# A fused kernel of attention, feed-forward and soft experts: its feed-forward stage in 48 units of 512 tokens instead of 64 of 384

### What does this kernel compute?

```python
h = x @ w_in                      # 1536 x 512 @ 512 x 2048
h2 = h * h
h3 = h2 * h
P = a[0] + a[1] * h + a[2] * h2 + a[3] * h3
Q = 1.0 + np.abs(b[0]) * np.abs(h) + np.abs(b[1]) * h2
g = P / (Q + 1e-06)
return (g @ w_out)                # 2048 x 512
```

### What was edited?

Units of 512 tokens (`TW`), three chunks (`NTC`), so 48 units of 12 + 12 matmuls, each of 512 columns. `xh` and `xl` of all tokens are made once, in the first units, and kept. h is not copied: VectorE reads it in its PSUM bank, and frees the bank after its third step on it (`p3_done`). Q is made as 1 + |h (|b0| + |b1||h|)|. The reciprocal, and its product with P, stay in two PSUM banks (`rbank`), so four banks are left for `x2` instead of six, and each group must be emptied before the next one starts there. ScalarE gets one more Abs in `rough`; POOL loses its three steps of the function and gets `g_lo` and `w_lo`. `gn` keeps its sign, so `x2` is subtracted.

```diff
-    NU = NPH * NCH * FP
+    NU = NPH * NTC * FP
-    GR = 4
+    GR = 3
...
-            x2bank = [bank[2:5], bank[5:8]]
+            x2bank = bank[2:6]
+            rbank = bank[6:8]
...
                 def from_h(n):
                     act.wait_ge(h_ready, n + 1)
                     if n >= 2:
                         act.wait_ge(w_done, n - 1)
-                    act.activation(ha[:, n % 2, :], hbank[n % 2][:, 0:HALF], ACT.Abs).then_inc(a_done, 1)
...
+                    act.activation(ha[:, n % 2, :], hbank[n % 2][:, :], ACT.Abs, scale=coef[:, 5:6])
                     if n >= 3:
-                        act.wait_ge(t3_done, n - 2)
-                    act.copy(hc[:, n % 3, :], hbank[n % 2][:, 0:HALF]).then_inc(h_taken, 1)
+                        act.wait_ge(pr_done, n - 2)
+                    act.activation(hp[:, n % 3, :], hbank[n % 2][:, :], ACT.Identity, bias=coef[:, 2:3],
+                                   scale=coef[:, 3:4]).then_inc(p1_done, 1)
                 def rough(n):
                     act.wait_ge(w_done, n + 1)
+                    act.activation(hw[:, n % 3, :], hw[:, n % 3, :], ACT.Abs).then_inc(wa_done, 1)
+                    act.wait_ge(wa_done, n + 1)
                     if n >= 2:
-                        act.wait_ge(r1_done, n - 1)
-                    act.activation(hr[:, n % 2, :], hw[:, n % 3, :], ACT.Ln, bias=qconst[:, 0:1]).then_inc(ln_done, 1)
+                        act.wait_ge(g_done, n - 1)
+                    act.activation(rbank[n % 2][:, :], hw[:, n % 3, :], ACT.Ln, bias=qconst[:, 0:1]).then_inc(ln_done, 1)
                     act.wait_ge(ln_done, n + 1)
-                    act.activation(hr[:, n % 2, :], hr[:, n % 2, :], ACT.Exp, scale=-1.0).then_inc(r_done, 1)
+                    act.activation(rbank[n % 2][:, :], rbank[n % 2][:, :], ACT.Exp, scale=-1.0).then_inc(r_done, 1)
...
+                for n in range(NU + 2):
+                    for F in split_at(n) if n < NU else []:
+                        w_lo(F)
+                    if 1 <= n < NTC:
+                        x_lo(n)
+                    if n >= 2:
+                        g_lo(n - 2)
...
             @block.vector
             def _(dve):
+                def from_h(n):
+                    dve.wait_ge(p1_done, n + 1)
+                    if n >= 3:
+                        dve.wait_ge(e_done, n - 2)
+                    dve.scalar_tensor_tensor(out=hw[:, n % 3, :], in0=ha[:, n % 2, :], scalar=absb[:, 0:1],
+                                             in1=hbank[n % 2][:, :], op0=ALU.add, op1=ALU.mult).then_inc(w_done, 1)
+                    dve.tensor_tensor(hp[:, n % 3, :], hp[:, n % 3, :], hbank[n % 2][:, :], ALU.mult).then_inc(p2_done, 1)
+                    dve.wait_ge(p2_done, n + 1)
+                    dve.scalar_tensor_tensor(out=hp[:, n % 3, :], in0=hp[:, n % 3, :], scalar=coef[:, 1:2],
+                                             in1=hbank[n % 2][:, :], op0=ALU.add, op1=ALU.mult).then_inc(p3_done, 1)
                 def to_g(n):
                     dve.wait_ge(r_done, n + 1)
-                    dve.scalar_tensor_tensor(out=he[:, :], in0=hw[:, n % 3, :], scalar=qconst[:, 0:1], in1=hr[:, n % 2, :],
+                    dve.scalar_tensor_tensor(out=he[:, :], in0=hw[:, n % 3, :], scalar=qconst[:, 0:1], in1=rbank[n % 2][:, :],
                                              op0=ALU.add, op1=ALU.mult).then_inc(e_done, 1)
...
+                    dve.wait_ge(p3_done, n + 1)
+                    dve.scalar_tensor_tensor(out=rbank[n % 2][:, :], in0=hp[:, n % 3, :], scalar=coef[:, 0:1],
+                                             in1=rbank[n % 2][:, :], op0=ALU.add, op1=ALU.mult).then_inc(pr_done, 1)
...
+                    dve.scalar_tensor_tensor(out=gn[:, n % 2, :], in0=he[:, :], scalar=2.0, in1=rbank[n % 2][:, :],
+                                             op0=ALU.subtract, op1=ALU.mult).then_inc(g_done, 1)
...
+                for n in range(NU + LAG + 1):
+                    G, j = divmod(n - LAG - FP, FP)
+                    if j == 0 and 0 <= G < NPH * NTC:
+                        for tt in range(TT):
+                            x2_part(G, tt)
+                    if n < NU:
+                        from_h(n)
                     if 1 <= n < NU + 1:
                         to_g(n - 1)
...
                 def products2(n):
                     G, ph, c, j, F = flat(n)
                     pe.wait_ge(gl_done, n + 1)
-                    if j == 0 and G >= 2:
-                        pe.wait_ge(x2_taken, TH * (G - 1))
-                    for tt in range(TH):
+                    for tt in range(TT):
+                        if j == 0 and G >= 1:
+                            pe.wait_ge(x2_taken, TT * (G - 1) + tt + 1)
```

More of the change, by code:

```diff
@@ L45, in clustered_attention_rational_ffn_soft_moe @@
     NCH = B * S // HALF
-    NTILE = B * S // P
+    NTOK = B * S
+    NTILE = NTOK // P
+    TW = 512
+    NTC = NTOK // TW
+    TT = TW // P
     FT = FF // P
@@ L131, in clustered_attention_rational_ffn_soft_moe @@
         x2 = sb("x2", [P, NTILE, DM])
-        wea = sb("wea", [P, NEARLY, KD * F2])
+        we0 = sb("we0", [P, KD * F2])
         ffn = ExitStack()
@@ L799, in _ @@
                     if F == FP + RAWR - 1:
-                        for L in range(NEARLY):
-                            load_ew(sp, L)
+                        load_ew(sp, 0)
+                        sp.wait_ge(xl_done, KD * NTC)
+                        load_ew(sp, 1)
             @block.scalar
@@ L812, in w_hi, with x_hi @@
                     act.copy(wh[:, F % WR, :, :], wraw[:, F % RAWR, :, :]).then_inc(wh_done, 1)
[L814 to L819, removed]
+                def x_hi(c):
+                    for kd in range(KD):
+                        act.copy(xh[:, kd, c * TW:(c + 1) * TW], x[:, kd, c * TW:(c + 1) * TW]).then_inc(xh_done, 1)
                 def from_h(n):
@@ L846, in g_hi @@
                         act.wait_ge(g_used, n - GR + 1)
-                    act.activation(gh[:, n % GR, :], gn[:, n % 2, :], ACT.Copy, scale=-1.0).then_inc(gh_done, 1)
-                x_hi(0, range(KD))
-                for n in range(NU + LAG):
+                    act.copy(gh[:, n % GR, :], gn[:, n % 2, :]).then_inc(gh_done, 1)
+                x_hi(0)
+                for n in range(NU + 2):
                     for F in split_at(n) if n < NU else []:
                         w_hi(F)
[L853 to L858, removed]
@@ L872, in _, with w_lo @@
[L872 to L888, removed]
+                def w_lo(F):
+                    pool.wait_ge(wh_done, F + 1)
+                    slot_free(pool, F)
+                    pool.tensor_tensor(wl[:, F % WR, :, :], wraw[:, F % RAWR, :, :], wh[:, F % WR, :, :].bitcast(F32),
+                                       ALU.subtract).then_inc(wl_done, 1)
@@ new lines, in x_lo, with g_lo @@
+                def x_lo(c):
+                    for kd in range(KD):
+                        pool.wait_ge(xh_done, KD * c + kd + 1)
+                        pool.tensor_tensor(xl[:, kd, c * TW:(c + 1) * TW], x[:, kd, c * TW:(c + 1) * TW],
+                                           xh[:, kd, c * TW:(c + 1) * TW].bitcast(F32), ALU.subtract).then_inc(xl_done, 1)
+                def g_lo(n):
+                    pool.wait_ge(gh_done, n + 1)
+                    if n >= GR:
+                        pool.wait_ge(g_used, n - GR + 1)
+                    pool.tensor_tensor(gl[:, n % GR, :], gn[:, n % 2, :], gh[:, n % GR, :].bitcast(F32),
+                                       ALU.subtract).then_inc(gl_done, 1)
@@ L915, in g_lo @@
[L915 to L921 removed]
+                    dve.wait_ge(pr_done, n + 1)
@@ L927, in x2_part @@
-                    if G < NCH:
-                        dve.tensor_copy(dst, src).then_inc(x2_taken, 1)
-                    else:
-                        dve.tensor_tensor(dst, src, dst, ALU.add).then_inc(x2_taken, 1)
-                for n in range(NU + LAG + TH + 1):
-                    for F in split_at(n) if n < NU else []:
-                        w_lo(F)
-                    if 2 <= n < NU + 2:
-                        g_lo(n - 2)
+                    src = x2bank[tt][:, :]
+                    dst = x2[:, (G % NTC) * TT + tt, :]
@@ new lines, in x2_part, with first_x_lo @@
+                    if G < NTC:
+                        dve.tensor_scalar(dst, src, -1.0, None, ALU.mult).then_inc(x2_taken, 1)
+                    else:
+                        dve.tensor_tensor(dst, dst, src, ALU.subtract).then_inc(x2_taken, 1)
+                def first_x_lo():
+                    for kd in range(KD):
+                        dve.wait_ge(xh_done, kd + 1)
+                        dve.tensor_tensor(xl[:, kd, 0:TW], x[:, kd, 0:TW], xh[:, kd, 0:TW].bitcast(F32),
+                                          ALU.subtract).then_inc(xl_done, 1)
@@ L982, in _ @@
             def _(sp):
-                for L in range(NEARLY, len(EW)):
+                for L in range(2, len(EW)):
```

(5 more changed lines are left out.)

124 lines of the change are left out of this document (46 added, 78 removed).

### What did one profiled run look like?

One profiled execution on the slowest core, in us unless ns is written; L12 is line 12 of the kernel. 1 busy time (PEld: TensorE's weight loads), 2 busy tenths in 40 slices (PEclk: granted clock), 3 DMA queues, 4 the chain that ended last, 5 costly groups with the idle time before them and its releaser, 6 DMA issues. The chain is left out here.

```text
span 840.2 us, 9537 instructions
## 1 busy us (share of the span) xinstructions
PE 642.5 (76%) x3077; PEld 429.6 (51%) x3077; DVE 573.4 (68%) x775; ACT 396.8 (47%) x818; POOL 450.8 (54%) x346
## 2 busy tenths in 40 slices
PE   3569989999899888487777778676877777668555
PEld 1326445555454443476666667565666666543111
DVE  2546666766767645688889998988989888842002
ACT  4105546455464346555655565656556555421002
POOL 2106667666575400687787877777877776400000
PEclk9999999999999999799999999999999999799887
DMA  8857354353341000250001000000100000078994
GB/s 198 207 132 196 86 129 106 83 147 79 86 112 40 1 1 0 76 225 26 25 1 50 2 26 25 26 26 0 51 0 1 1 1 1 0 301 313 389 387 162
DMA packets 64370, 78.11 MB, mean 93 GB/s; under 512 B 30688, under 2 KB 41024, under 8 KB 64320
## 3 DMA queue, kind: packets, MB, share of 16 engines
q1 hardware_dynamic: 64320, 77.50, 30.7%
HBM read 51.48 MB, written 3.15 MB: 65 GB/s over the span
## 5 line engine op out<-in xcount | busy, mean ns | idle before, releaser
L593 ACT ACTIVATE pr<-bank 128x384 f32<-128x384 f32 x192 | 89.3, 489 | 137.8 <-PE bank L498 136.2
L707 DVE TENSOR_REDUCE pmax<-bank 128x1 f32<-128x384 f32 x192 | 104.2, 555 | 67.4 <-PE bank L475 66.9
L967 PE MATMUL bank<-wh,gl 128*128 128x512 f32 x192 | 84.8, 442 | 73.0 <-DVE gl L919 73.0
L386 POOL TENSOR_TENSOR psm<-pr,psm 128x768 f32<-128x768 f32 x52 | 98.2, 1889 | 44.1 <-ACT pr L593 43.1
L956 PE MATMUL bank<-xh,wl 128*128 128x384 f32 x256 | 90.1, 352 | 30.0 <-POOL xl L869 16.0
L847 ACT ACTIVATE gh<-gn 128x384 fp32r<-128x384 f32 x64 | 33.5, 523 | 164.0 <-DVE gn L912 164.0
L869 POOL TENSOR_TENSOR xl<-x,xh 128x384 fp32r<-128x384 f32 x64 | 86.0, 1355 | 41.4 <-ACT xh L819 41.4
L498 PE MATMUL bank<-ops 128*128 128x384 f32 x384 | 104.6, 371 | 0.2 <-DMA ops<-mrow 0.2
L876 POOL TENSOR_SCALAR hu<-ha,absb 128x384 f32<-128x384 f32 x64 | 54.6, 853 | 87.3 <-ACT ha L826 87.3
L475 PE MATMUL bank<-ops 128*128 128x384 f32 x192 | 78.2, 417 | 23.9 <-DVE pmax L707 13.8
L498 PEld LDWEIGHTS bank<-ops 128*128 128x128 f32 x384 | 65.1, 193 | 54.6 <-issue 44.4
(11 more groups left out here) (159 smaller groups left out, 1116.2 us busy)
## 6 DMA issues: line engine op xcount, KB each, us to landing
web<-in_moe_w_dram SPq DMA_DIRECT2D x40, 512.0 KB, 11.3
wea<-in_moe_w_dram SPq DMA_DIRECT2D x24, 512.0 KB, 8.7
ops<-hi SPq DMA_DIRECT2D x48, 192.0 KB, 3.3
wraw<-in_moe_w_in_dram SPq DMA_DIRECT2D x16, 256.0 KB, 2.8
wraw<-in_moe_w_out_dram SPq DMA_DIRECT2D x16, 256.0 KB, 3.0
kqn<-in_k_dram SPq DMA_DIRECT2D x16, 192.0 KB, 3.2
kqn<-in_q_dram SPq DMA_DIRECT2D x16, 192.0 KB, 3.7
ops<-hi SPq DMA_DIRECT2D x32, 96.0 KB, 2.5
```

What stands on the lines that cost most here:

```text
L386: eng.tensor_tensor(psm[:, g % 2, :, :], pr[:, n % PR, :, :], prev, ALU.add).then_inc(psum_added, 1)
L593: act.activation(pr[:, n % PR, head, :], sbank[e % SR][:, 0:HALF], ACT.Exp, scale=SCALE).then_inc(exp_done, 1)
L707: dve.tensor_reduce(pmax[:, idx // 2, idx % 2:idx % 2 + 1], mbank[n % 2][:, 0:HALF], AX.X, ALU.max).then_inc(mx_taken, 1)
L967: last = pe.matmul(x2bank[G % 2][tt][:, :], g_[:, n % GR, tt * P:(tt + 1) * P], w_[:, F % WR, 1, :], start=(j == 0 and g_ is gl), stop=(j ...
```

### How fast was the old version?

| | |
|---|---|
| span of the profiled execution | 840.2 us |
| median of three runs | 838.6 us |
| mean granted TensorE clock | 0.953 of full |
| busy, share of the span | PE 76%, DVE 68%, POOL 54%, ACT 47% |
| attention | 0 to 338 us |
| feed-forward | 338 to 739 us |
| experts | 739 to 840.2 us |

### What was expected?

A ring of waits between ScalarE and VectorE bounds the kernel; after it, TensorE. 370 start + 255 matmuls + 11 group waits + 5 end = 641, plus 101.2: span 742.5, so 741 us predicted; range 729 to 767.

### What happened to the run time?

Change in run time: -11.4%.

The changed kernel takes 743.13 us (median, 739.71 to 744.27), the kernel before 839.15 (837.12 to 841.03). The ratio is 0.8858, its 95% interval 0.8834 to 0.8883. The forecast was 741 us, its likeliest case 731 to 752. The profiled execution of the changed kernel has a span of 742.5 us and took 744.27, the longest of its four.

The account below looks back on a forecast made before the run.

Parts of the forecast that it names:

- The ring stops setting the pace: Feed-forward steady part: the wait chain gn, gh, Abs, Ln, Exp, to_g closes over two units, 3.6 us a unit, before 5.79.
- a ring still closed: Feed-forward units: gh, Abs, Ln, Exp, from_h, to_g still run one after the other, 7.1 us a unit, 815 us; chance 4%.
- VectorE: Feed-forward units: six operations with one PSUM input, 4.4 us with handoffs, plus 0.63 for x2: 5.0 us, 0.5 under TensorE.
- a VectorE that becomes the bound: Feed-forward units: 0.2 us more per VectorE operation makes 6.2 us a unit, over TensorE's, so 774 us; chance 17%.
- slower than before: Feed-forward units: VectorE operations with PSUM input stretch as two-input ones do, 9.6 us a unit, some 937 us; chance 3%.
- PSUM as an input: VectorE's six operations: no extra cost taken; by the skill's rule an estimated 0.39 us a unit dearer, some 4 us in sum.
- The x2 wait: TensorE at each new group of four units: waits 1.0 us for VectorE to empty the x2 banks, eleven times, 11 us.
- The three-unit lag: Feed-forward units: gl(n) is ready 14.3 us after products1(n) ends, TensorE asks after 16.6: 2.3 us to spare.
- a chain longer than the lag: Feed-forward units: one unit's chain exceeds 16.6 us, each us beyond costing 16 in all; with 1 us, 757; chance 8%.
- Start: Feed-forward block's begin: POOL's queue lets products2(0) start at 370.3 us; first 12 matmuls at half of full speed.
- End: Feed-forward block's end: the last two gl come late, 2.5 us, and four x2 parts take 2.5 us.
- The kept parts: Attention part untouched, feed-forward block beginning near 338 us; last stage bounded by weight transfers, 101.2 us kept.

Follow-up runs that it names:

- the one-unit ring: The changed kernel with ScalarE copying gh(n-1) instead of gh(n-2) ahead of rough(n), so the ring closes in one unit: 851.9 us, ratio 1.0161.
- the SBUF experiment: The changed kernel, but from unit 8 on ScalarE copies h to SBUF and the reciprocal is kept in SBUF: 774.3 us, ratio 0.9237.
- the seven experiments on the changed kernel: The changed kernel with ring closed in one unit, SBUF operands, an added VectorE step, two products, earlier x2 parts, reordered start, or both last edits: 713.3 to 851.9 us.
- the reordering alone: The kernel before with only the order changed: ScalarE takes gh behind from_h, VectorE takes gl behind to_g: 818.6 us, ratio 0.976.
- the other start: The changed kernel with weight slices 2 and 3 split one turn earlier and POOL doing gl ahead of xl: 737.6 us, ratio 0.8783.
- two products: The changed kernel without both matmuls with wl, the weights' low half, so 16 matmuls a unit instead of 24: 713.3 us, ratio 0.8514.

### Why was the prediction right, step by step?

- *The ring stops setting the pace.* Right: 3.2 us of wait in place of 164.0, and the one-unit ring is the only experiment that ends above the kernel before. The rival of a ring still closed was priced at 7.1 us a unit and 815 us; run, it takes 8.1 and 851.9. Its sum left out ScalarE's `ha` and `hp` of the next unit (1.38 us from 510.00 to 511.38), which stand between Exp and `from_h`.
- *TensorE is late next.* Right, and the size too: 24 x 0.2275 = 5.46 us a unit against 5.54, a group of 23.00 against 23.2.
- *VectorE.* The six steps were forecast at 4 x 0.74 + 2 x 0.68; they take 741 to 749 ns (four) and 680, 687 (two); an x2 part takes 0.68 against 0.63. The write into PSUM that no row of before had costs nothing: `bank<-hp` takes 749 ns, `hw` with an SBUF output 746. So the rivals of a VectorE that becomes the bound, or slower than before, did not come, and the SBUF experiment shows what they would have needed: stretched steps.
- *PSUM as an input.* The rule of the Trainium skill (VectorE: DVE Perf Modes, section "The TRN2 errata — SBUF-src ops pay a fixed extra latency per instruction") would have made each step with a PSUM operand dearer. At 512 columns too nothing of it is seen: 743 ns for `he` from SBUF alone, where POOL does not interfere, and 741 with a bank.
- *ScalarE and POOL hidden.* Right: 176.49 and 84.02 busy of 253 us.
- *The x2 wait.* Right in place and count; 0.97 us each, 11 times, against 1.0. Emptying the banks a turn earlier removes it.
- *The three-unit lag.* Right: TensorE waits for a `gl` only at the first unit (367.0 us) and at the end (628.0), so the rival of a chain longer than the lag did not come.
- *Start.* Right in path and size: first matmul 5.8 us after the begin (341.15 less 335.32) against 6.0; `products2(0)` at 31.7 against 32.3, behind POOL's queue of `wl`, `xl`, `wl`, `xl`, `gl`, which runs without a gap from 351.05 to 366.98. The clock was off: at half of it, 0.50 in 341.1 to 344.7, ran the first 8 matmuls, not 12, and then 11 more from 353.5 and 8 from 361.8, which the sum did not have. These 19 cost little, since POOL's queue set the pace there.
- *End.* The late `gl` cost 2.12 us against 2.5 for two; then 8 matmuls ran at half of the clock, 1.7 us more, which the sum did not have:

```profile
628.00:631.00 3.00, 3.00 (x7) 2.40 (x8) 0.24 (x1) 0.62 (x1) 1.28 (x1) 0.51 0.00 0
631.50:635.00 3.50, 3.50 (x17) 2.82 (x15) 0.00 (x0) 0.00 (x0) 0.00 (x0) 1.00 0.00 0
```

- *The kept parts.* Two terms were off and cancelled. The attention part ended at 335.3 us, not 338.0; the last block took 104.4, not 101.2, at a clock of 0.78 against 0.86. A last block other than 101 us was one of the prediction's own signs of being wrong. Inside the block small misses cancel too: 1104 matmuls take 251 us against 255, the x2 waits with their restart 12.8 against 11, the end some 7 against 5. So the mechanism and each large term were right, but that the span comes out at the 742.5 us of the sum is luck. Two rows in order of time show a place where the last block lost time, the product with `dex`: first now, then before.

```profile
654.74 4.48 PE L1026 MATMUL bank<-x,dex 128*32 128x512 f32 x24 [1.20 <-ACT dex L1114]
```

```profile
756.16 2.78 PE L1026 MATMUL bank<-x,dex 128*32 128x512 f32 x24 [1.20 <-ACT dex L1115]
```

The same 24 matmuls take 4.48 us now and 2.78 before. I don't put either term down to the change. It leaves the operations and shapes of these blocks as they were and only moves `x`, its transpose and some buffers to other places in SBUF. In the seven experiments on the changed kernel, which all have that same code, the last block took 98 to 104 us, which takes in the 100.9 of before (from its first `web` load), and the attention part ended at 332 to 335 us. What sets the clock there from one execution to the next stays open.

### What carries over to other kernels?

Where no engine is full, look for the chain that closes on itself in one turn, and give it a second turn; but check what stands behind it, since here the reordering alone found VectorE stretched by POOL and brought a fifth of the gain. Leave operands in PSUM when VectorE and POOL would otherwise both work from SBUF (here 34 of the 98.5 us, the saved copy included), and count what that costs in banks: the four x2 banks brought the next wait, and the place in VectorE's order at which they are emptied was worth 14 us.

### What did the runs show of the hardware?

- A VectorE step with two SBUF inputs and a POOL operation take turns: the one that starts second waits. With the operands in SBUF all 36 steps that started 0.1 us or more behind POOL's ended 0.54 to 0.56 us after it (up to 1.79 us beside `gl` and 2.72 beside `wl`, where a step alone takes 0.68 to 0.75); a step that started first kept its length, and POOL's lengthened (`wl` 2.96 us in place of 2.39). A step with one input in PSUM is not touched: 676 to 751 ns in all 48 units.
- TensorE's clock fell to half, 1.2 GHz, after waits as short as 2.0 to 2.3 us (628.0 here; 354.9 and 361.9 us with the other start: 0.50 granted in both), and stayed there for about 3 us. There a wait of 2 us cost about 1.5 us more (7 or 8 matmuls at 0.43 in place of 0.23). After the 0.97 us waits it stayed at 1.00. It is not a matter of the wait's length alone: with two products the wait of 3.05 us that ended at 467.49 was followed by 1.00 in 467.5 to 470.0, that of 2.73 at 425.11 by 0.50. What decides between them stays open.
